# Attention on one core: values of two groups computed one behind the other, with a third buffer for the turned probabilities

**Profile.** One profiled execution on the slowest core, in us unless ns is written; L12 is line 12 of the kernel. 1 busy time (PEld: TensorE's weight loads), 2 busy tenths in 40 slices (PEclk: granted clock), 3 DMA queues, 4 the chain that ended last, 5 costly groups with the idle time before them and its releaser, 6 DMA issues.

```text
span 591.5 us, 10023 instructions
## 1 busy us (share of the span) xinstructions
PE 572.9 (97%) x3171; PEld 455.3 (77%) x3172; DVE 310.9 (53%) x697; ACT 224.1 (38%) x685; POOL 154.3 (26%) x170
## 2 busy tenths in 40 slices
PE   5999999999999999999999999999999999999995
PEld 4777777768888788888888878888888888545883
DVE  5999999875666665666566631573613003012010
ACT  2788888743333333433434323203203203210011
POOL 5666666651101111223322210100300300311002
PEclk9999999999999999999999999999999999999998
DMA  9667777300000062000000000000492200560001
GB/s 181 154 172 179 175 173 199 77 21 19 18 18 18 37 243 78 18 18 35 18 18 18 18 19 19 32 1 0 157 401 81 86 0 1 162 236 26 0 1 67
DMA packets 68876, 47.21 MB, mean 80 GB/s; under 512 B 54744, under 2 KB 56760, under 8 KB 68848
## 3 DMA queue, kind: packets, MB, share of 16 engines
q1 hardware_dynamic: 64560, 40.49, 23.3%
q0 software_dynamic: 1920, 5.77, 2.8%
q10 hardware_dynamic: 2368, 0.59, 0.5%
HBM read 37.40 MB, written 9.96 MB: 80 GB/s over the span
## 4 chain that ended last, share of the span: by engine, by line
PE 93%; DVE 3%; DMA 2%; issue 1%; ACT 1%; POOL 0%; ACTq 0%; POOLq 0%; DVEq 0%
PE bank L603 17%; PE pair L603 16%; PE pair L1114 14%; PE bank L1127 7%; PE pair L1127 6%; PE pair L736 6%; PE pair L764 4%; PE pair L720 3%; PE pair L1184 3%; PE pair L734 3%; PE bank L1784 2%; PE bank L747 2%; PE pair L1762 2%; PE pair L1009 2%; PE bank L1023 2%; PE bank L1204 1%
## 5 line engine op out<-in xcount | busy, mean ns | idle before, releaser
L1657 POOL TENSOR_TENSOR rstd<-ln_small 128x1 f32 (+1 forms) x18 | 26.4, 1464 | 168.4 <-DVE ln_small L671 168.4
L1080 POOL DMA_INDIRECT out<-work,lead_sidx x18 | 18.9, 1048 | 189.8 <-ACT work L1073 155.2
L603 PE MATMUL pair<-w_hi,x_hi 128*128 128x512 f32 x144 | 58.7, 408 | 0.0
L603 PE MATMUL pair<-w_hi,x_lo 128*128 128x512 f32 x144 | 56.5, 393 | 0.0
L603 PE MATMUL bank<-w_hi,lnT_hi 128*128 128x512 f32 x144 | 56.3, 391 | 0.0
L603 PE MATMUL pair<-w_lo,x_hi 128*128 128x512 f32 x144 | 56.2, 390 | 0.0
L603 PE MATMUL bank<-w_lo,lnT_hi 128*128 128x512 f32 x144 | 56.1, 390 | 0.0
L603 PE MATMUL bank<-w_hi,lnT_lo 128*128 128x512 f32 x144 | 56.1, 390 | 0.0
L1062 DVE SCALAR_TENSOR_TENSOR lead_h<-pair,lead_h 128x512 fp32r<-128x512 f32 x18 | 12.5, 692 | 73.3 <-ACT lead_h L1058 73.3
L1114 PE MATMUL pair<-big_x,lead_hi 128*128 128x512 f32 x128 | 50.3, 393 | 0.1
L1114 PE MATMUL pair<-big_x,lead_lo 128*128 128x512 f32 x128 | 49.9, 390 | 0.0
(11 more groups left out here) (276 smaller groups left out, 1270.8 us busy)
## 6 DMA issues: line engine op xcount, KB each, us to landing
entry<-in_moe_w SPq DMA_DIRECT2D x12, 1024.0 KB, 8.0
arena<-in_q SPq DMA_DIRECT2D x32, 144.0 KB, 2.9
x_dram<-work SPq DMA_DIRECT2D x18, 256.0 KB, 2.0
arena<-in_moe_w SPq DMA_DIRECT2D x8, 512.0 KB, 7.4
arena<-in_k SPq DMA_DIRECT2D x28, 144.0 KB, 3.2
arena<-in_v SPq DMA_DIRECT2D x16, 144.0 KB, 2.3
work<-in_v SPq DMA_DIRECT2D x16, 135.0 KB
arena<-in_moe_w_in SPq DMA_DIRECT2D x8, 256.0 KB, 3.2
```

The costliest lines, as they stand in the source:

```text
L603: ins = pe.matmul(ps[:, cols], a, b, start=first and n == 1, stop=last and n == 3 * len(lhs))
L1657: pool.tensor_tensor(rstd[:, bass.ds(t, 1)], var_eps, minus_half, ALU.pow).then_inc(rstd_ready, 1)
```

**Starting point.**

| what | value |
|---|---|
| time, median of 3 | 593.78 us (593.25 to 594.1) |
| profiled execution, its own time | 593.29 us |
| its span in the profile | 591.5 us |
| TensorE busy | 572.9 us, 97% |
| VectorE busy | 310.9 us, 53% |
| ScalarE busy | 224.1 us, 38% |
| GpSimd busy | 154.3 us, 26% |
| granted TensorE clock over the span | 0.996 |

**Task.**

```python
# attention: batch 4, 8 heads, 576 tokens, head_dim 64, float32
rel = pos[:, None] - pos[None, :]
mask_local = (rel >= 0) & (rel < 32)                                   # heads 0..3
mask_strided = (rel >= 0) & (pos[None, :] % 32 == pos[:, None] % 32)   # heads 4..7
scores = np.where(masks, scale * (q @ k.T), -1e9)
attn = np.exp(scores - scores.max(-1)); attn /= attn.sum(-1) + 1e-9
x = (attn @ v)                       # [4*576, 512] once the heads are side by side
h = x @ w_in                         # 512 -> 1024
sm = softmax(h); solu = h * sm
x2 = (layer_norm(solu) * g_ln) @ w_out                                 # 1024 -> 512
logits = x2 @ w_gate + modality_bias[modality_id]; e_idx = argmax(logits)
out = gate * (relu(x2 @ w1[e_idx]) @ w2[e_idx])                        # 8 experts, 512 -> 1024 -> 512
```

**Change tried.** The values of groups are no longer computed one group in each step. At every odd step of TensorE the values of the groups five and four steps back are computed one behind the other; even steps have none. ScalarE copies the output five steps back instead of four. `probs_T` gets a third buffer, and its copy waits for the group three back instead of two. To make room for that buffer, three small tiles of the modality bias, used after the attention, lie in the place of the turned local queries. `o_ps` keeps its two buffers.

```diff
-        probs_T = [work[:, (2 + b) * HALF:(3 + b) * HALF] for b in range(2)]
+        probs_T = [work[:, (2 + b) * HALF:(3 + b) * HALF] for b in range(2)] + [take(HALF)]
...
-        mod_n, mod_f = take(NT), take(NT)
+        mod_n, mod_f = (q_T[0][:, i * NT:(i + 1) * NT] for i in range(2))
...
-        bias_tmp = take(NT * E)
+        bias_tmp = q_T[0][:, 2 * NT:2 * NT + NT * E]
...
@@ values @@
-                                        v_tile(local, t, hh), probs_T[g % 2][0:keys, at_:at_ + rows],
+                                        v_tile(local, t, hh), probs_T[g % 3][0:keys, at_:at_ + rows],
...
@@ TensorE step @@
-                    if lagged(i, g, 4):
-                        values(*lagged(i, g, 4))
+                    if g % 2 == 1:
+                        for lag in (5, 4):
+                            if lagged(i, g, lag):
+                                values(*lagged(i, g, lag))
...
@@ ScalarE step @@
-                    if lagged(i, g, 4):
-                        take_o(*lagged(i, g, 4))
+                    if lagged(i, g, 5):
+                        take_o(*lagged(i, g, 5))
...
@@ take_p on VectorE @@
-                wait(dve, summed, c - 1)
-                dve.tensor_copy(probs_T[g % 2][0:keys, 0:2 * len(tiles) * rows],
+                wait(dve, summed, c - 2)
+                dve.tensor_copy(probs_T[g % 3][0:keys, 0:2 * len(tiles) * rows],
                                 pT_ps[g % 2][0:keys, 0:2 * len(tiles) * rows]).then_inc(p_out, 1)
```

**After the run.** Change in run time: +0.21%.

The changed kernel took 595.13 us, the median of 16 runs (593.8 to 596.89), against 593.7 us for the kernel before (16 runs, 593.0 to 594.95). The ratio is 1.0021, with a 95% interval of 1.0011 to 1.0031: slower by 0.2%, about 1.4 us. The profiled execution of the changed kernel was one of its long ones, 596.53 us, with a span of 594.7 us.

What follows compares the result with a forecast made beforehand. TensorE was taken to bound the attention, VectorE close behind. Per iteration 0.48 us saved less 0.35 and 0.03 us of waits left 0.1 us, 0.8 us over eight: 593.0 us forecast, range 590.4 to 596.0.

Steps and rivals of the forecast that it cites:

- TensorE saves time by entering the values half as often: Attention: 24 of 48 visits to the values go, saving at most 3.8 us, 0.48 us in each of eight iterations.
- 0.16 us for each visit: Attention values on TensorE: fixed cost per visit, 0.34 us for four matmuls less 0.18 us for their work.
- the output bank: Second values of a pair wait for ScalarE's later copy: about 0.35 us in the last odd step, 0.05 or less elsewhere.
- the step that kept 0.1 us per iteration: Attention iteration: 0.48 us saved less 0.35 and 0.03 us of output-bank waits keeps 0.1 us, 0.8 us over eight.
- VectorE at 9.40 of 10 us: Attention: VectorE's busy time, named as close behind TensorE's 9.79 of 10 us.
- the third buffer and the moved bias tiles cost nothing: Third buffer keeps VectorE's copy from waiting at no cost; moved bias tiles lie off the path.

**Why the prediction was wrong.**

The prediction said 593.0 us, inside 590.4 to 596.0, most likely a little faster. The kernel took 595.13 us, 1.4 us more than before: inside the range, and on the other side.

**The main cause is that the output copy comes one step later.** The second values of a pair need an output bank whose copy by ScalarE now stands behind the exponentials of the step just before. With only that copy moved later in the kernel before, nothing paired, the time was 595.45 us, against 593.92 for the kernel before beside it, and the iteration 14.16 us against 13.84. With the copy put ahead of the exponentials in the changed kernel, the time fell from 595.13 to 593.61 us and the iteration from 13.97 to 13.59. That removes the loss and brings no gain, because a wait for VectorE and late loads take what TensorE saves.

How an iteration divides, from the timelines (six steps, 0 to 5; us):

| kernel | steps 0, 1 | steps 2, 3 | steps 4, 5 | iteration |
|---|---|---|---|---|
| before | 4.96 | 4.46 | 4.42 | 13.84 |
| changed | 4.73 | 4.53 | 4.71 | 13.97 |
| changed, output copied early | 4.67 | 4.20 | 4.72 | 13.59 |

With the copy early, two pairs of steps are 0.29 and 0.26 us shorter than before, and the third is 0.30 us longer. The late copy takes 0.06 and 0.33 us from the first two.

**Right: TensorE saves time by entering the values half as often.** The prediction took 0.16 us for each visit, from one product group of eight instructions (0.52 us) and one of four (0.34 us). That was too small. With no other engine in the way, two steps with one visit took 0.29 us less than two steps with two visits (4.67 against 4.96 us, 4.17 against 4.46). The missing part shows on the chain: the mask product of the scores takes 0.35 us behind the values and 0.21 us behind the turned keys, so leaving the values costs too. If the third pair is worth the same (an estimate, as it always waited for something), the most to be had was 24 x 0.29 = 7.0 us, not 3.8. The values are written to half of the output partitions at a time and the products around them to all. The Trainium skill, TensorEngine Tiling (Array Packing), Key Properties, says that changing the tiling mode drains TensorE. The 0.29 us agrees with a cost at each change, and no run here separates a drain from other causes.

**Right in kind and in sum, wrong in place: the output bank.** The prediction gave it 0.35 us in step 5 and 0.03 for the other two pairs, 0.38 in all, and putting the copy early brought 0.38 us (13.97 - 13.59). But the wait is in step 3, 0.28 us. In step 5 it is hidden behind a longer wait; once VectorE was lighter it showed there, as 0.20 us.

**Wrong: the step that kept 0.1 us per iteration.** The sum was 0.48 us saved less 0.38 for the output bank. Of the 0.48 only 0.25 was there (13.84 - 13.59), so the sum came out at 0.25 - 0.38 = -0.13 us. The prediction missed that the turning of the next keys in step 5 waits for VectorE's copy of the keys turned in step 4, since they share one pair of banks. Before, the values of step 4 filled that time; in the changed kernel step 4 has none, TensorE comes early, waits 0.56 us, and then still has both groups of values to do. VectorE at 9.40 of 10 us was named in the prediction and then given no price. Instead of 0.1 us gained, each of iterations 2 to 7 lost 0.07 us on the average ((83.43 - 83.00) / 6).

**Also missed: the limits stand one behind the other.** Taking the late copy away leaves VectorE's keys (0.72 us). Moving the pairs to even steps, away from the keys, leaves the output bank (0.38 us) and loads of keys (0.56 us, iteration 13.94 us). Leaving out an addition on VectorE leaves the output bank and the loads (13.86 us). With that addition left out and the copy early the kernel took 591.71 us, and waited for loads of keys and values (3.5 and 2.0 us in all). That is no gain of the pairing: with the same addition left out, the kernel before took 588.88 us. No form of the pairing that was measured was faster than its partner without it by more than the noise; the nearest, with the copy early, is level (593.61 against 593.67 us). The prediction did not price the loads. Pairing has the loads of the next local values issued 1.8 us later in each iteration, with those of keys behind them, and the changed kernel itself waited 1.04 us for values in its last iteration. What the loads cost was read from the traces; no run moved them.

**What of the 1.4 us is accounted for.** In the profiled executions iterations 2 to 7 give 0.43 us. The last iteration with the passage to the feed-forward layer gives 0.12, the 1.04 us wait for values included, so it would have been shorter than before without that wait. The last steps of the first iteration give 0.29 (5.38 against 5.09 us from the scores of step 4 on). That is 0.84 us, where the 11 shorter runs are 1.0 us above the kernel before. Two more differences may be of these executions and not of the change. Steps 1 and 2 of the first iteration, ahead of any values, took 4.74 against 3.94 us, but 3.68 in the changed kernel with the early copy, which does the same there. And the one profiled spent 1.56 us more in the layers behind the attention, where the granted clock was 0.65 from 134 to 136 us and 0.50 from 136 to 138. Why the changed kernel falls into this more often was not tried. Its wait ahead of the last values is longer, 0.66 us where it was 0.34, but that alone does not do it: the kernel with the early copy had the same two waits (0.66 and 0.94 us) in its profiled execution and the granted clock stayed at 1.00 there.

**Not contradicted: the third buffer and the moved bias tiles cost nothing.** VectorE's copy into the third buffer takes 0.56 us, as into the two others, and the bias arithmetic on GpSimd the same 0.2 to 0.5 us per instruction. No run changed only these.

**What to carry to other kernels.**

When an operation is batched to save a fixed cost, list every buffer whose release moves with it and every wait that the batch now stands behind; a batch behind a wait delays all that follows by its full length. The copy that frees a bank should go ahead of the long work of its engine as soon as its input is there; here that one order was worth 1.5 us. Where TensorE looks 98% busy and another engine 94%, make that other engine lighter first: leaving out the addition of 1e-9 and the wait behind it (each row sum holds an exp(0) = 1, so in float32 the addition changes nothing) brought 4.8 us in the kernel before, where the pairing lost 1.4. And compare a change with a partner that has the same other edits, since a gain on top of another edit can belong to that edit alone.

**What the hardware showed that was not expected.**

A 96 x 4 addition on VectorE, which takes 0.15 us elsewhere, took 0.80 us beside a subtraction of GpSimd, and ended with it. Kernel after, one line for each engine, twice (75.14 + 0.81 = 75.95, 74.65 + 1.27 = 75.92; and 62.03 against 62.01):

```profile
74.65 1.27 POOL L582 TENSOR_TENSOR w_lo<-arena,w_hi  x1
...
75.14 0.81 DVE L886 TENSOR_SCALAR row_stats<-row_stats 96x4 f32<-96x4 f32 x1
```

```profile
60.74 1.27 POOL L582 TENSOR_TENSOR w_lo<-arena,w_hi  x1
61.23 0.80 DVE L886 TENSOR_SCALAR row_stats<-row_stats 96x4 f32<-96x4 f32 x1
```

The Trainium skill, SBUF — State Buffer, Who interferes with whom, says that VectorE and GpSimd share a port pair as an exclusive lock, and that tensor_scalar can be one of the operations that need it. The trace agrees, with the addition ending 0.02 to 0.03 us behind GpSimd. No run took GpSimd's subtraction away, so this is read and not tested. It is a likely reason why so small an instruction was worth so much: it sat on VectorE's chain, with 0.73 us of the chain from 52 to 66.5 us in the changed kernel. In the kernel before the same addition took 0.49 us (74.38 to 74.87 us, GpSimd until 74.85), as VectorE came to it later.
